# Moving four subtractions from GpSimd to VectorE, and reordering some loads and products, in a fused attention and feed-forward kernel

### Which function is being tuned?

```
scores = scale * q @ k^T, kept for 0 <= row - column < 64
attn   = softmax(scores);  x = attn @ v            # 4 x 576 x 512
h      = relu(x @ w_in)                            # 4 x 576 x 1024
gate   = sigmoid(3-tap convolution of h along the sequence)
y      = (h * gate) @ w_out                        # 4 x 576 x 512
u, v   = halves of relu(y @ w_in2);  v_n = layer norm of v
out    = (u * (w_spatial @ v_n + b_spatial)) @ w_out2
```

### What was edited?

The low parts of w_in's second half (`in_low` for pieces 4 to 7) go from GpSimd to VectorE, between x's low part of the third round and the reciprocals of the fifth; a new semaphore, `split_lo_late`, counts them. GpSimd's normalisation of the fifth round comes right after its two w_out transfers and no longer between the carries. The sixth block of v is loaded ahead of w_in's second half, and one of three key and query steps behind it. In rounds 4 and 5 three down pieces come ahead of the transposes, and the sixth low part of w_out is made one round later.

```diff
@@ -180,6 +180,7 @@
         qk_second = sem("qk_second")
         qk_rest = sem("qk_rest")
         qk_last = sem("qk_last")
+        qk_step = sem("qk_step")
         qk_third = [sem(f"qk_third{i}") for i in range(3)]
         v_loaded = [sem(f"v_loaded{i}") for i in range(3)]
         v_first = [sem(f"v_first{i}") for i in range(2)]
@@ -193,6 +194,7 @@
         in_hi_loaded = sem("in_hi_loaded")
         out_hi_loaded = [sem(f"out_hi_loaded{i}") for i in range(2)]
         split_lo_in = sem("split_lo_in")
+        split_lo_late = sem("split_lo_late")
         split_lo_out = sem("split_lo_out")
         in2_hi = sem("in2_hi")
         in2_lo = sem("in2_lo")
@@ -375,9 +377,11 @@
             sp.wait_ge(score_done, 2)
             load_v(2)
             load_v(3)
-            load_steps(1, 0, 3, qk_third[0])
             load_v(4)
+            load_steps(1, 0, 2, qk_third[0])
+            load_v(5)
             sp.dma_start(raw_in[:, :, F // 2:F], w_in_t[:, :, F // 2:F]).then_inc(in_loaded[1], 16)
+            load_steps(1, 2, 3, qk_step)
 
             last_reader = (3, 6, 8)
             for n in range(DOUBLES):
@@ -394,12 +398,12 @@
                         if g < B * NB:
                             load_v(g)
                 if n == 0:
-                    load_v(5)
                     load_v(6)
                     sp.dma_start(raw_out_a, w_out_t[:, 0:OUT_A, :]).then_inc(out_loaded[0], 16)
                 if n == RAMP - 1:
 
-                    sp.wait_ge(split_lo_in, N_PIECES)
+                    sp.wait_ge(split_lo_in, KT)
+                    sp.wait_ge(split_lo_late, KT)
                     sp.dma_start(raw_out_b, w_out_t[:, OUT_A:FT, :]).then_inc(out_loaded[1], 16)
 
             sp.wait_ge(score_done, DOUBLES)
@@ -451,6 +455,8 @@
                 for b, j in steps:
                     if b and j % 3 == 0:
                         pe.wait_ge(qk_third[j // 3], 16 * b)
+                    if b == 1 and j == 2:
+                        pe.wait_ge(qk_step, 16)
 
 
                 free = {1: 0, 2: 0, 3: 1}.get(n, n)
@@ -527,7 +533,7 @@
                     n = FT * c + f
                     if c == 0 and f % KT == 0:
 
-                        pe.wait_ge(split_lo_in, N_PIECES // 2 if f == 0 else N_PIECES)
+                        pe.wait_ge(split_lo_late if f else split_lo_in, KT)
                     if f >= 3:
 
                         pe.wait_ge(relu_done, n - 2)
@@ -597,7 +603,7 @@
                         scores(n + 2)
                     values(n)
 
-                    early = 0 if n + 2 < DOUBLES or n + 1 == DOUBLES else share // 2
+                    early = 3 if n in (RAMP + 1, RAMP + 2) else 0 if n + 2 < DOUBLES or n + 1 == DOUBLES else share // 2
                     for i in range(done, done + early):
                         down_piece(c, i)
                     if n + 1 < DOUBLES:
@@ -952,6 +958,12 @@
                 vec.tensor_copy(prob_t[:, :, :].rearrange("p (c i) n -> p c (i n)", c=2), pt_ps[:, :, :]
                                 ).then_inc(prob_t_done, 1)
 
+            def in_low(i):
+
+                dve.wait_ge(split_hi_in, i - KT + 1)
+                vec.tensor_tensor(in_piece(win[1], i), in_piece(raw_in, i), in_piece(win[0], i).bitcast(F32),
+                                  ALU.subtract).then_inc(split_lo_late, 1)
+
             def out_low(t):
 
                 dve.wait_ge(out_loaded[0 if t < OUT_A else 1], 16)
@@ -1028,6 +1040,8 @@
             softmax_maximum(4)
             reciprocals(3)
             x_low(2)
+            for i in range(KT, N_PIECES):
+                in_low(i)
             reciprocals(4)
             copy_transposed(3)
 
@@ -1043,6 +1057,7 @@
                     if n == RAMP:
                         out_low(3)
                     if n == RAMP + 1:
+                        out_low(5)
                         out_low(6)
                     x_low(n)
                     if n + 1 < DOUBLES:
@@ -1056,8 +1071,6 @@
                         reciprocals(n + 2)
                     if i == 0:
                         gate_low(c, FT - 1)
-                    if n == RAMP:
-                        out_low(5)
                     if n == RAMP + 1:
                         out_low(7)
                 keep_x2(c, KT - 1)
@@ -1238,11 +1251,8 @@
 
             def in_low(i):
 
-                if i < KT:
-                    pool.wait_ge(in_loaded[0], 16)
-                    pool.wait_ge(in_hi_loaded, 16)
-                else:
-                    pool.wait_ge(split_hi_in, i - KT + 1)
+                pool.wait_ge(in_loaded[0], 16)
+                pool.wait_ge(in_hi_loaded, 16)
                 pl.tensor_tensor(in_piece(win[1], i), in_piece(raw_in, i), in_piece(win[0], i).bitcast(F32),
                                  ALU.subtract).then_inc(split_lo_in, 1)
 
@@ -1268,8 +1278,6 @@
 
                 for f in range(FT):
                     n = FT * c + f
-                    if c == 0 and f == 2:
-                        normalise(RAMP + 1)
                     if n >= 3:
 
                         pool.wait_ge(gated_done, n - 2)
@@ -1293,10 +1301,9 @@
             pool.wait_ge(trans_done, RAMP)
             pl.memset(h_pad[:, :, 0:2], 0.0).then_inc(zero_cols, 1)
             normalise(3)
-            for i in range(4, N_PIECES):
-                in_low(i)
             pl.dma_start(wout[0][:, 0:OUT_A, :], w_out_t[:, 0:OUT_A, :]).then_inc(out_hi_loaded[0], 16)
             pl.dma_start(wout[0][:, OUT_A:FT, :], w_out_t[:, OUT_A:FT, :]).then_inc(out_hi_loaded[1], 16)
+            normalise(4)
             for c in range(NC - 1):
                 carries(c)
                 edges(c + 1)
```

### Where does the old version spend its time?

The page is one execution under the profiler, slowest core; times in us unless marked ns, Lnnn a source line. Parts: engine busy times, 40 slices in busy tenths (PEclk is TensorE's granted clock), DMA queues, the critical chain, the costliest instruction groups (busy, mean ns, idle before and its releaser), DMA issues.

```text
span 494.4 us, 9372 instructions
## 1 busy us (share of the span) xinstructions
PE 479.7 (97%) x3797; PEld 431.7 (87%) x3797; DVE 271.8 (55%) x480; ACT 245.3 (50%) x648; POOL 92.0 (19%) x155
## 2 busy tenths in 40 slices
PE   7889799999999999999999999999999999999997
PEld 5689689888888888888899989989998999999996
DVE  3769965895739855695369555733063503441130
ACT  3868654984548652884078385154213521262112
POOL 2694131223114213132021110000000100010000
PEclk9999999999999999999999999999999999999999
DMA  8986153013400321012200600001000110002002
GB/s 321 389 295 183 53 190 107 0 44 107 151 1 0 107 85 47 0 44 81 111 3 1 206 0 1 1 0 73 25 0 3 48 49 1 1 7 90 1 0 97
DMA packets 15023, 36.17 MB, mean 73 GB/s; under 512 B 1410, under 2 KB 1410, under 8 KB 14980
## 3 DMA queue, kind: packets, MB, share of 16 engines
q1 hardware_dynamic: 13396, 32.43, 19.0%
q0 software_dynamic: 1584, 3.15, 2.2%
HBM read 30.85 MB, written 4.72 MB: 72 GB/s over the span
## 4 chain that ended last, share of the span: by engine, by line
PE 87%; DVE 6%; DMA 2%; ACT 2%; issue 1%; POOL 1%; SPq 0%; POOLq 0%; ACTq 0%; DVEq 0%
PE dense L442 44%; PE pt_ps L442 11%; PE score L442 10%; PE pt_ps L665 6%; PE score L665 6%; PE dense L514 3%; DMA x2keep<-w_in 2%; PE pt_ps L491 2%; PE score L477 2%; DVE tmp L982 2%; ACT vp L718 1%; DVE wr L959 1%; DVE ar L967 1%; DVE tmp L992 1%; PE score L464 1%
## 5 line engine op out<-in xcount | busy, mean ns | idle before, releaser
L442 PE MATMUL dense<-xr,wr 128*128 128x512 f32 (+2 forms) x480 | 101.4, 371 | 1.6 <-DVE xr L943 1.6
L442 PE MATMUL dense<-ar,wr 128*128 128x512 f32 (+2 forms) x456 | 100.1, 374 | 2.4 <-DVE wr L959 2.4
L442 PEld LDWEIGHTS dense<-xr,wr 128*128 128x128 f32 x480 | 87.8, 188 | 14.1 <-DVE xr L943 1.7
L442 PEld LDWEIGHTS dense<-ar,wr 128*128 128x128 f32 x456 | 82.2, 188 | 14.3 <-DVE wr L959 3.3
L982 DVE SCALAR_TENSOR_TENSOR tmp<-tmp,taps 128x512 f32<-128x512 f32 (+2 forms) x80 | 59.1, 740 | 22.6 <-ACT tmp L763 21.2
L442 PE MATMUL dense<-wr,xr 128*128 128x512 f32 x216 | 49.7, 390 | 0.0
L718 ACT ACTIVATE vp<-score,bias 128x128 f32<-128x128 f32 x128 | 44.9, 380 | 9.6 <-DVE bias L928 8.9
L1236 POOL TENSOR_TENSOR vp<-vp,recip 128x1024 f32<-128x1024 f32 x16 | 30.9, 1932 | 90.8 <-DVE recip L937 90.8
L442 PEld LDWEIGHTS dense<-wr,xr 128*128 128x128 f32 x216 | 40.4, 188 | 8.2
L1324 POOL TENSOR_TENSOR ident<-ident,minus_half 128x1 f32<-128x1 f32 x18 | 9.9, 549 | 150.3 <-DVE ident L1105 150.3
L755 ACT ACTIVATE tmp<-dense 128x512 f32<-128x512 f32 (+2 forms) x40 | 21.9, 547 | 32.1 <-PE dense L442 32.1
(11 more groups left out here) (121 smaller groups left out, 703.0 us busy)
## 6 DMA issues: line engine op xcount, KB each, us to landing
vp<-v_rows SPq DMA_DIRECT2D x32, 256.0 KB, 3.9
qk<-qk_steps SPq DMA_DIRECT2D x10, 768.0 KB, 4.5
out_t<-vp SPq DMA_DIRECT2D x16, 288.0 KB, 2.1
x2keep<-w_in SPq DMA_DIRECT2D x2, 1024.0 KB, 11.0
qk<-w_in SPq DMA_DIRECT2D x1, 2048.0 KB, 9.0
qk<-qk_steps SPq DMA_DIRECT2D x3, 512.0 KB, 4.8
x2keep<-w_out SPq DMA_DIRECT2D x1, 1280.0 KB, 14.4
wr<-w_out POOLq DMA_DIRECT2D x1, 1280.0 KB, 8.2
```

What stands on the lines that cost most here:

```text
L442: last = mm(dst, stationary(a, t), moving(c, t), start=(t == 0 and n == 0), stop=(t == of - 1 and n == 2))
```

### How long did it take before?

| what | value |
|---|---|
| time, median of three | 496.26 us (496.09 to 496.55) |
| profiled execution: its own time, span | 496.2 us, 494.4 us |
| TensorE busy (PE) | 479.7 us, 97% |
| VectorE, ScalarE, GpSimd busy (DVE, ACT, POOL) | 271.8, 245.3, 92.0 us |
| granted clock of TensorE | 1.00 throughout |
| VectorE ends x's low part of the third round (L943), first column tile starts | 27.2 us, 27.27 us |
| GpSimd, four low parts of w_in's second half (L1246) | 27.77 to 32.8 us |

### What was predicted before the run?

TensorE was taken to set the end almost everywhere; waits of 2.4, 1.2 and 0.7 us made 4.3 us, less 0.5 us gave 3.8 us won, so 492.5 us, range 491.6 to 494.3.

### Did it help?

Change in run time: -0.78%.

The changed kernel takes 492.46 us (median of four runs, 491.63 to 493.47) against 496.40 us for the kernel before, measured beside it (also four runs); the ratio is 0.9922, 95% interval 0.9899 to 0.9945. The forecast was 492.5 us. One later run of the kernel before, with a clock of 0.853 and 529.84 us, belongs to a slower state that whole executions fall into, and is compared with nothing here.

A forecast was written before the change was run, and what follows sets the result against it.

The forecast's parts named there:

- Low parts of w_in on VectorE: Four subtractions, about 0.60 us each, fill VectorE's idle 27.2 to about 30 us; chain 2.5 to 3.0 us earlier removes 2.4 us.
- The way to slower that was feared: GpSimd stalls each moved subtraction; four end at 42 us, fifth column tile waits 5.3 us; about 499.7 us, slower 0.04.
- Order of the pieces: Three down pieces, about 1.7 us, before transposes cover 1.2 us of normalisation waits; the earlier maximum covers 0.7 us for exponentials.
- Cause of the 3.69 us tap: Convolution's second tap took 3.69 us against 0.64 across GpSimd's 1.91 us normalisation; 3.0 us lost heading VectorE's chain.
- The 0.5 us taken off for a new short wait: Allowance for TensorE waiting anew at a later round, reducing the 4.3 us gain to 3.8 us.
- Nothing is added to TensorE: Claim that the change gives TensorE no extra work, so no time was charged for any.
- the dense run starts at the same place: TensorE's dense run was expected to start unchanged, because the bytes queued ahead of w_in's second half stay the same.

### Why was the prediction right, and which of its steps were not?

The forecast of 492.5 us held (492.46), and its main cause is the measured one: TensorE stood still for 4.3 us between 45 and 76 us because VectorE and what hangs on it were late, and the change takes 3.9 us of that away. Two parts do it, each for its own waits. That the median came within 0.1 us of the forecast is luck: two errors, told below, cancel in it.

**Low parts of w_in on VectorE: right.** The forecast was that four subtractions of about 0.60 us fill idle time of VectorE, that the chain to the first down pieces then comes 2.5 to 3.0 us earlier, and that the 2.4 us of waits for w_out's low parts go. The four took 2.49 us together in the changed kernel, the chain came 2.65 us earlier at the third tile (38.61 to 35.96 us, without the load order, where the dense run begins as before), and with this part alone the kernel took 493.75 us against 496.32, 2.57 us less, with a wait of 0.4 us left. The way to slower that was feared, each of the four held up by GpSimd for over 3 us, did not come: without the load order one of them took 1.51 us beside a normalisation, the others 0.68 us.

**Order of the pieces: right in what it brings, with one cause left out.** Three down pieces ahead of the transposes were to cover 1.2 us of waiting for the normalisation, and the earlier maximum 0.7 us for the exponentials. With the order alone, including the later sixth low part of w_out, the kernel took 494.66 us, 1.66 us less, and in the changed kernel both waits are gone. The two parts alone add to 4.23 us; the whole change at the full clock brought 4.26 us (496.32 to 492.06 us, with four warming matmuls, of which more below). What the forecast didn't name is why the maximum comes early enough: before, the sixth low part of w_out met a 2.10 us normalisation on GpSimd and took 2.38 us ahead of that maximum, where others take 0.68 us. Making it a round later took it out of the way, and the maximum came 2.06 us earlier (58.76 against 56.70 us, with the low parts on VectorE and the same start of the dense run). This move and the three pieces were not tried apart.

**Cause of the 3.69 us tap: only half right.** The forecast laid it on GpSimd's normalisation, which met the taps. That such a meeting holds up a tap was seen again: with the low parts on VectorE and the normalisation put back between the carries, a tap took 1.784 us against a median of 0.620 us. But this cost 0.2 us of time (492.26 against 492.06 us, inside the spread), because the normalisation was over at 33.65 us and not at 36.5 us; the third tile's taps began at 36.41 us even so, 2.2 us earlier than before the change. What counts is that GpSimd is free of its four subtractions, which ended at 32.8 us and pushed all that followed there into the taps; the place of the normalisation by itself counts little. The tap began at 33.25 us and the normalisation at 34.59 us; what held it in those 1.3 us is open. GpSimd was issuing a w_out transfer then, but VectorE's subtractions in the changed kernel lie across the same issues and take 0.68 us each. Neither that nor an early normalisation with the subtractions left on GpSimd was tried by itself.

**The 0.5 us taken off for a new short wait: a mis-sized term.** No wait appeared at a later round. The fourth set of down pieces still waits 0.38 us, since a 1.22 us maximum lies between the third and the fourth low part of w_out. Against that, each stop that went gave back more than its idle time: 27 matmuls took 5.51 us in three parts before and take 4.93 us in one run, 0.29 us more for each of the two stops that went. At the full clock 3.9 us of waits and 0.58 us of these come to 4.5 us, close to the 4.6 us measured.

**"Nothing is added to TensorE", the dense run starts at the same place: wrong in about half the runs.** The dense run of 84 matmuls began at 31.93 us in the profiled execution, 1.7 us later than before, because the clock fell to 1.2 GHz within the first tile: its 12 matmuls took 3.58 us instead of 2.37 us, and the transposes behind them took 1.44 instead of 1.03 us. Without this the changed kernel takes 491.63 and 491.86 us (about 4.6 us less than before), with it 493.05 and 493.47 us. So the median met the forecast by two errors against each other: a larger gain at the full clock, and a loss of about 1.5 us in two of the four runs.

The clock falls without the change, too. Of 18 runs of the kernel before that ran beside the experiments, four had a mean clock of 0.993 to 0.997 and took 496.14 to 496.88 us; the 14 at 0.999 or 1.000 took 495.92 to 496.89 us, the same. Whether the change makes the fall more frequent (two of four runs, and three of five without its load order) is not shown by so few. Why it cost nothing before is argued from one trace, with the order of the pieces alone and the fall: TensorE, late by the slow tile, waited 0.37 us for w_out's low parts instead of 2.4 us. With the waits gone, the loss reaches the end. Four warming matmuls (their result is not used) in the idle stretch ahead of the first tile held the clock at 0.999 or more in all 15 runs of three kernels that had them, and the whole change then took 492.06 us (491.81 to 492.21).

The load order changed nothing that could be measured: with the warming matmuls, 491.96 us without it and 492.06 us with it.

### What carries over to other kernels?

Look for the elementwise pieces on a slow engine that end just before a dense chain on a faster one begins, and for idle time of the faster engine ahead of that chain: here 5.03 us of GpSimd became 2.49 us of VectorE for 2.57 us of time. Where TensorE waits for a product of a long chain, put matmuls whose inputs are ready ahead of the wait. Look for VectorE instructions with two SBUF operands that take far longer than their like, and move them out of the time of a long GpSimd instruction. When the waits behind a stretch are gone, losses in that stretch that they hid, such as a low clock, begin to count; look at the clock of every run, and not of the profiled one alone.

### What did the runs show of the hardware?

- TensorE's clock fell to 1.2 GHz behind a stretch in which it had done 64-column products and then stood still for 2.2 us; without the load order it fell in three of five runs and stayed in two (1.55 us idle in the profiled one, at the full clock). With the order of the pieces alone it fell in the profiled run with 1.84 us idle ahead of those products and 1.57 us behind them. With four 512-column matmuls in the stretch and 0.74 to 1.52 us idle behind them, it stayed in 15 of 15. The Trainium skill (TensorE: Matmul & The Clock Gate, "What's actually happening") says that the clock gate follows how busy TensorE has recently been; these runs agree.
- A VectorE tap that reads two operands from SBUF took 1.784 us, and 0.620 us as a rule, when GpSimd's 1.89 us normalisation lay beside it. A subtraction of two SBUF operands took 2.38 us, and 0.68 us as a rule, beside a 2.10 us normalisation. A copy of the transposes from PSUM took 1.18 us across such a normalisation (without the load order) and 1.22 us elsewhere. The Trainium skill (GPSIMD Engine Reference, "1. Specifications") says that GpSimd shares its SBUF interfaces with VectorE and contends with instructions that have two SBUF inputs; the rows agree.
- A stop of TensorE between 384-column matmuls at the full clock cost 0.29 us more than its idle time (27 matmuls in 1.82 + 1.84 + 1.85 us with two stops, in 4.93 us with none).
